# One launch of attention, soft mixture and squared-ReLU layer: transfer order at the pairs of heads, the end of the attention, and a first chunk of hidden rows that is not stacked

**Profile.** How to read it: one execution, slowest core, us unless ns; L and a number is a source line. 1 busy time by engine, 2 the same in 40 slices (tenths; PEclk the granted TensorE clock), 3 DMA queues, 4 the chain that set the end, 5 groups by cost and what they waited for, 6 DMA issues and landing times.

```text
span 405.8 us, 9594 instructions
## 1 busy us (share of the span) xinstructions
PE 368.7 (91%) x3946; PEld 274.4 (68%) x3946; DVE 219.7 (54%) x464; ACT 185.2 (46%) x517; POOL 37.0 (9%) x71
## 2 busy tenths in 40 slices
PE   2898798989868889997989999999999999999995
PEld 1576476666646633335667888888888888888884
DVE  0697869769767475314876433434344343444442
ACT  1887557567474101015575434344343443434331
POOL 2413112211221000001120000000000000000000
PEclk9999989989999989999999999999999999999998
DMA  7979958987976989999800100101010010100001
GB/s 210 311 262 354 333 216 306 333 290 254 336 272 200 368 328 374 393 387 386 328 1 2 52 0 12 41 2 52 0 40 15 0 53 0 53 0 26 27 27 52
DMA packets 37884, 67.93 MB, mean 167 GB/s; under 512 B 4560, under 2 KB 15056, under 8 KB 37840
## 3 DMA queue, kind: packets, MB, share of 16 engines
q1 hardware_dynamic: 37840, 67.31, 46.9%
HBM read 62.85 MB, written 4.46 MB: 166 GB/s over the span
## 4 chain that ended last, share of the span: by engine, by line
PE 74%; DVE 9%; ACT 7%; issue 6%; DMA 3%; SPq 0%; POOL 0%; DVEq 0%; ACTq 0%
PE bank L661 14%; PE bank L663 14%; PE bank L662 14%; PE bank L548 4%; PE bank L636 4%; PE bank L379 4%; PE bank L576 4%; PE bank L356 3%; PE bank L366 3%; ACT p_sb L679 2%; PE bank L424 2%; DMA q_sb<-qT 1%; PE bank L432 1%; PE bank L390 1%; PE bank L399 1%
## 5 line engine op out<-in xcount | busy, mean ns | idle before, releaser
L661 PE MATMUL bank<-w_hi,h_hi 128*128 128x512 f32 x272 | 107.3, 394 | 0.7 <-DVE h_lo L1042 0.7
L662 PE MATMUL bank<-w_lo,h_hi 128*128 128x512 f32 x272 | 106.3, 391 | 0.0
L663 PE MATMUL bank<-w_hi,h_lo 128*128 128x512 f32 x272 | 106.1, 390 | 0.0
L781 ACT ACTIVATE relu_sb<-bank 128x512 f32<-128x512 f32 (+1 forms) x72 | 41.3, 573 | 105.3 <-PE bank L636 105.3
L1040 DVE CAST h_hi<-sq_sb 128x512 fp32r<-128x512 f32 (+1 forms) x72 | 29.7, 412 | 103.7 <-ACT sq_sb L785 103.7
L663 PEld LDWEIGHTS bank<-w_hi,h_lo 128*128 128x128 f32 x272 | 51.0, 188 | 11.1
L661 PEld LDWEIGHTS bank<-w_hi,h_hi 128*128 128x128 f32 x272 | 51.1, 188 | 9.6 <-DVE h_lo L1042 1.1
L662 PEld LDWEIGHTS bank<-w_lo,h_hi 128*128 128x128 f32 x272 | 51.4, 189 | 8.1
L679 ACT ACTIVATE p_sb<-p_sb,stat 128x128 f32<-128x128 f32 x128 | 49.7, 391 | 13.7 <-DVE stat L807 13.6
L1042 DVE TENSOR_TENSOR h_lo<-sq_sb,h_hi 128x512 fp32r<-128x512 f32 (+1 forms) x72 | 47.8, 663 | 2.5
L785 ACT ACTIVATE sq_sb<-relu_sb 128x512 f32<-128x512 f32 (+1 forms) x72 | 43.8, 608 | 2.3
(11 more groups left out here) (137 smaller groups left out, 365.3 us busy)
## 6 DMA issues: line engine op xcount, KB each, us to landing
w<-w SPq DMA_DIRECT2D x10, 2048.0 KB, 11.6
v_sb<-v SPq DMA_DIRECT2D x16, 640.0 KB, 6.2
w<-w SPq DMA_DIRECT2D x20, 512.0 KB, 11.4
k_sb<-kT SPq DMA_DIRECT2D x16, 336.0 KB, 5.7
y<-y_sb SPq DMA_DIRECT2D x17, 256.0 KB, 2.0
q_sb<-qT SPq DMA_DIRECT2D x16, 256.0 KB, 5.6
w_in<-w_in SPq DMA_DIRECT2D x4, 1024.0 KB, 14.3
w_raw<-w_out SPq DMA_DIRECT2D x4, 1024.0 KB, 14.4
```

Source lines behind the costliest of these rows:

```text
L661: pe.matmul(y[:], hh, wh, start=(f == 0), stop=False, skip_group_check=True)
L662: pe.matmul(y[:], hh, wl, start=False, stop=False, skip_group_check=True)
L663: ins = pe.matmul(y[:], hl, wh, start=False, stop=(f == 15), skip_group_check=True)
L781: act.activation(relu_sb[j % 2][:, 0:2 * w], bank[4 + j % 3][:, 0:2 * w], ACT.Relu).then_inc(s_relu, 1)
```

**Starting point.**

| what | value |
|---|---|
| time, median of 2 runs | 406.67 us (406.51 to 406.83) |
| the profiled execution's own time | 407.57 us |
| span of the profiled execution | 405.8 us |
| PE (TensorE matmul) busy | 368.7 us, 91% |
| DVE (VectorE) busy | 219.7 us, 54% |
| ACT (ScalarE) busy | 185.2 us, 46% |
| chain that ended last, by engine | PE 74%, DVE 9%, ACT 7%, issue 6%, DMA 3% |
| line 781, ReLU, 128x512, mean | 573 ns |
| line 785, Square, 128x512, mean | 608 ns |
| line 1040, high part of h, mean | 412 ns |
| line 1042, low part of h, mean | 663 ns |
| lines 661 to 663, the matmuls into y | 816 matmuls, 390 to 394 ns each, overlapping |

**Task.**

```python
# attention: 4 batches, 8 heads, 512 local and 32 global tokens, head width 64
s_g = scale * q_g @ k_all.T ; out_g = sm(s_g) @ v_all
s_ll = where(|i - j| <= 32, scale * q_l @ k_l.T, -1e9) ; s_lg = scale * q_l @ k_g.T
out_l = sm(concat(s_lg, s_ll)) @ concat(v_g, v_l)
x = concat(out_g, out_l) as [2176, 512]
# soft mixture: 8 experts, 4 slots each, F = 1024
logits = x @ phi
d = softmax(logits, over tokens) ; slot_input = d.T @ x
slot_out[e] = relu(slot_input[e] @ w1[e]) @ w2[e]
c = softmax(logits, over slots) ; x = c @ slot_out
# last layer, F = 2048
h = relu(x @ w_in) ; y = (h * h) @ w_out
```

**Patch.**

- SyncE issues keys and queries of both units of a pair before it waits for value buffers. The weight of the pair follows when the transposes of the unit two before have ended, then both units' values. Half of the eighth weight is issued with the seventh.
- At the end of the attention, three units' logits go behind the last transposes, the last `xT` copy moves from VectorE to ScalarE, and 5 `keep_warm` transposes go.
- The first chunk's `up` uses no stack: `up_first` makes six matmuls of 32 rows out of `g4` and a new tile `c_first`. For it c is turned with four copies in place of three.
- GpSimd alone writes `g_stack` (for chunk 1 on) and makes one quarter of the first `w_out` part's high half; ScalarE and VectorE no longer copy into the stack.
- The first ReLU, Square and split go in halves. `gated(1)` moves from ahead of the first y matmuls to behind the first group. `keep_warm` counts are 5 and 7 in place of 12 and 6.
- Buffers of queries and keys are laid out in another order, so that half the eighth weight fits under those that are freed last.

```diff
-            for u in range(NU + 2):
-                if u < NU:
-                    queries_keys(u)
...
-                if (i := turn_of(u, 4, 2, NEARLY)) is not None:
-                    weight(pieces[i])
-                if 1 <= u <= NU:
-                    values(u - 1)
...
+            for i in range(NEARLY):
+                u = 4 + 2 * i
+                for n in (u, u + 1):
+                    if n < NU:
+                        queries_keys(n)
+                sp.wait_ge(s_tr, 2 * (u - 2) + 1)
+                weight(pieces[i])
+                if u == NU:
+                    sp.wait_ge(s_gqk, NG - 1)
+                    sp.wait_ge(s_scores, NU - 2)
+                    half_of_second(pieces[7], 0)
+                for n in (u - 1, u):
+                    if n < NU:
+                        values(n)
 
             sp.wait_ge(s_gqk, NG)
             sp.wait_ge(s_scores, NU)
-            weight(pieces[7])
+            half_of_second(pieces[7], 1)
...
+            hi, _, raw = (part[:, 2:4, :] for part in w_part(0))
+            pool.wait_ge(s_h1, 4)
+            pool.wait_ge(l_wout[0], 16)
+            pool.tensor_copy(hi, raw).then_inc(s_whip, 1)
+            pool.wait_ge(s_whip, 1)
             for f in range(4):
-                pool.wait_ge(s_ghi, f + 1)
-                for i in range(4):
-                    cols = slice(512 * f + 128 * i, 512 * f + 128 * i + 128)
-                    ins = pool.tensor_copy(g_stack[32:64, cols], g4[f % 2][32 * i:32 * i + 32, 0, :])
-                ins.then_inc(s_gsp, 1)
+                pool.wait_ge(s_glo, f + 1)
+                for r, part in enumerate((0, 0, 1)):
+                    for i in range(4):
+                        cols = slice(512 * f + 128 * i, 512 * f + 128 * i + 128)
+                        ins = pool.tensor_copy(g_stack[32 * r:32 * r + 32, cols], g4[f][32 * i:32 * i + 32, part, :])
+                    ins.then_inc(s_gsp, 1)
+                    pool.wait_ge(s_gsp, 3 * f + r + 1)
...
-                if step == NU:
-                    pe.wait_ge(s_xts, NU - 1)
-                    for u in range(NU - NP, NU - 1):
-                        logit_rows(bank[2], u)
...
+            for u in range(NU - NP, NU - 1):
+                logit_rows(bank[2], u)
...
-            keep_warm(bank[0], 5)
...
-            keep_warm(bank[7], 12)
+            keep_warm(bank[7], 5)
...
+            def up_first(j):
+                pe.wait_ge(s_glo, j // 2 + 1)
+                if j >= 2:
+                    pe.wait_ge(s_relu, j - 1)
+                for n, (gp, cp) in enumerate(((0, 0), (0, 1), (1, 0))):
+                    for f in range(2):
+                        i = 2 * (j % 2) + f
+                        rows = slice(32 * i, 32 * i + 32)
+                        ins = pe.matmul(bank[FIRST_BANKS[i]][:, 0:256], g4[j // 2][rows, gp, :], c_first[rows, cp, :],
+                                        start=(n == 0), stop=(n == 2))
+                ins.then_inc(s_up, 1)
...
             up(0)
             up(1)
-            gated(1)
-            keep_warm(bank[7], 6)
-            first_up = {1: 2, 2: 3, 5: 4, 6: 5, 9: 6, 10: 7, 11: 8, 13: 9, 15: 10}
+            keep_warm(bank[7], 7)
+            first_up = {2: 2, 3: 3, 5: 4, 6: 5, 9: 6, 10: 7, 11: 8, 13: 9, 15: 10}
...
-                    if k == 0 and f in (3, 7):
-                        gated(f // 4 + 2)
+                    if k == 0 and f in (0, 3, 7):
+                        gated(f // 4 + (f > 0) + 1)
...
+            act.wait_ge(s_xt, NU)
+            act.copy(xT[(NU - 1) % XB][:], bank[5][:]).then_inc(s_xts, 1)
...
-            g_first(0)
-            for j in range(NUP):
+            act.wait_ge(s_up, 1)
+            act.activation(relu_sb[0][:, 0:256], bank[FIRST_BANKS[0]][:, 0:256], ACT.Relu).then_inc(s_arelu, 1)
+            act.wait_ge(s_arelu, 1)
+            act.activation(sq_sb[0][:, 0:256], relu_sb[0][:, 0:256], ACT.Square).then_inc(s_asq, 1)
...
+            w_low(dve, 0, 0)
+            hi, lo, sq = h_hi[0][:, 0, :], h_lo[0][:, 0, :], sq_sb[0][:, 0:256]
+            dve.wait_ge(s_asq, 1)
+            dve.tensor_copy(hi, sq).then_inc(s_ahi, 1)
+            dve.wait_ge(s_ahi, 1)
+            dve.tensor_tensor(lo, sq, hi.bitcast(F32), ALU.subtract).then_inc(s_alo, 1)
```

More of the change, by code:

```diff
@@ L70, in build @@
         phi = put("phi", [128, NC, SLOT])
+        c_first = at("c_first", [128, 2, 256], F32R, top[0])
         logits = put("logits", [128, NT, SLOT])
@@ L97, in build @@
         QB, KB, VB, PB, XNB, XB = 3, 4, 3, 3, 6, 4
-        q_sb = [put(f"q_sb{i}", [128, SL]) for i in range(QB)]
-        k_sb = [put(f"k_sb{i}", [128, KW]) for i in range(KB)]
-        qg_sb = [put(f"qg_sb{i}", [128, 2, 2 * SG]) for i in range(2)]
+        q_of, k_of, qg_of = {}, {}, {}
+        for units in ((NU - 4, NU - 3), (NU - 2, NU - 1)):
+            for u in units:
+                k_of[u % KB] = put(f"k_sb{u % KB}", [128, KW])
+            for i in {u % QB for u in units if u > NU - 4} - q_of.keys():
+                q_of[i] = put(f"q_sb{i}", [128, SL])
+            g = units[0] // 2 % 2
+            qg_of[g] = put(f"qg_sb{g}", [128, 2, 2 * SG])
+            if units[1] == NU - 3:
+                top[0] = area_a + WS // 2
+        q_sb, k_sb, qg_sb = ([of[i] for i in range(n)] for of, n in ((q_of, QB), (k_of, KB), (qg_of, 2)))
         v_of = {i: put(f"v_sb{i}", [128, NWIN, 128]) for i in ((NU - 3) % VB, (NU - 2) % VB, (NU - 1) % VB)}
@@ L117, in build @@
         hT = put("hT", [128, F1 // 128, 128])
-        g4 = [at(f"g4_{i}", [128, 2, 128], F32R, top[0] - F1 * 4 + 1024 * i) for i in range(2)]
+        g4 = [at(f"g4_{i}", [128, 2, 128], F32R, top[0] - F1 * 4 + 1024 * i) for i in range(4)]
         c_arg = put("c_arg", [128, NT, SLOT])
-        c_rep = [put(f"c_rep{i}", [128, 4, 3, SLOT]) for i in range(2)]
-        c_repg = put("c_repg", [128, 3, SLOT])
+        c_rep = [put(f"c_rep{i}", [128, 4, 4, SLOT]) for i in range(2)]
+        c_repg = put("c_repg", [128, 4, SLOT])
         assert top[0] <= nc.sbuf_usable_end, (top[0], nc.sbuf_usable_end)
@@ L167, in build @@
         s_o, s_os, s_oT, s_oTs = sem("s_o"), sem("s_os"), sem("s_oT"), sem("s_oTs")
-        s_g, s_ghi, s_glo, s_gsa, s_gsp, s_gs = (sem(n) for n in ("s_g", "s_ghi", "s_glo", "s_gsa", "s_gsp", "s_gs"))
+        s_g, s_ghi, s_glo, s_gsp = (sem(n) for n in ("s_g", "s_ghi", "s_glo", "s_gsp"))
+        s_arelu, s_asq, s_ahi, s_alo, s_whip, s_wlop = (sem(n) for n in ("s_arelu", "s_asq", "s_ahi", "s_alo", "s_whip", "s_wlop"))
         s_whi = sem("s_whi")
@@ L188, in build @@
         NUP = 8 * len(chunks)
+        FIRST_BANKS = [4, 5, 6, 1]
         def w_part(i):
@@ L196, in w_low @@
             hi, lo, raw = (part[:, rows, :] for part in w_part(i))
-            eng.wait_ge(s_whi, 2 * i + half + 1)
+            eng.wait_ge(s_whi, 2 * i + half + (i == 0))
             eng.tensor_tensor(lo, raw, hi.bitcast(F32), ALU.subtract).then_inc(s_wlo[i], 1)
@@ L229, in weight, with half_of_second @@
                 sp.dma_start(w_sb[p][:], t[p[0]][p[1]].rearrange("(c p) f -> p c f", p=128)).then_inc(l_w[p], 16)
+            def half_of_second(p, i):
+                sp.dma_start(w_sb[p][:, 4 * i:4 * i + 4, :], t["w2"][p[1]][512 * i:512 * i + 512, :]
+                             .rearrange("(c p) f -> p c f", p=128)).then_inc(l_w[p], 16)
             sp.dma_start(mask[:], t["mask"]).then_inc(l_mask, 16)
             sp.dma_start(ident[:], t["ident"]).then_inc(l_const, 16)
-            for u in range(NU + 2):
-                if u < NU:
-                    queries_keys(u)
-                if u == 1:
-                    sp.dma_start(fold[:], t["fold"]).then_inc(l_late, 16)
-                    sp.dma_start(phi[:], t["phi"].rearrange("(c p) s -> p c s", p=128)).then_inc(l_late, 16)
-                if (i := turn_of(u, 4, 2, NEARLY)) is not None:
-                    weight(pieces[i])
-                if 1 <= u <= NU:
-                    values(u - 1)
+            queries_keys(0)
+            queries_keys(1)
+            sp.dma_start(fold[:], t["fold"]).then_inc(l_late, 16)
+            sp.dma_start(phi[:], t["phi"].rearrange("(c p) s -> p c s", p=128)).then_inc(l_late, 16)
+            values(0)
+            for u in (2, 3):
+                queries_keys(u)
+                values(u - 1)
+            for i in range(NEARLY):
[12 more added lines that the diff above has]
+                        values(n)
             sp.wait_ge(s_gqk, NG)
             sp.wait_ge(s_scores, NU)
-            weight(pieces[7])
+            half_of_second(pieces[7], 1)
             def half_weight(p, i):
@@ L572, in second @@
                         if hf == 0 and c == 0:
-                            pe.wait_ge(l_w[p], 16)
+                            pe.wait_ge(l_w[p], 32 if p == pieces[7] else 16)
                         if hf == 1 and c % 2 == 0:
@@ L590, in turn_c @@
                 for j in range(4):
[L591 removed]
```

(84 more changed lines are left out.)

**Estimate beforehand.** The prediction took TensorE, or what feeds it, to bound all three changed places. Gains of 3.2 us (last layer), 1.1 us (end of attention) and 1.3 us (start) sum to 5.6 us, giving 401.1 us, range 397.5 to 404.8.

**Outcome.** Run time went up by 2.0%.

The changed kernel is slower: its ratio to the kernel before is 1.0205, with a 95% interval of 1.0148 to 1.0262. Executions of one kernel differ by some per cent, and every ratio here compares only those within 1.5% of the fastest of their kernel, while the medians are over all. The median of its 11 runs is 419.11 us (414.34 to 424.54), and that of 10 runs of the kernel before 409.88 us (406.51 to 412.61).

What follows compares the result with a forecast made beforehand.

Steps and rivals of the forecast that it cites:

- gain at the start: Start of the attention: sixth unit's queries, landing at 34.99 us, issued some 8 us sooner, end a wait; 1.3 us gain.
- the rest of the attention: Attention between its start and end: no transfer on its chain, so no gain expected.
- The way to the other side: Weights a step later put 2 MB ahead of values, whose waits outweigh the keys' gain; 408 us; slower by over 2%: 0.02.
- The other half of that sentence: Experts: their saturated transfers end later and hold up the shorter last layer; part of the 408 us case.
- The last layer: Last layer: 2.2 us gained before the first y matmul, 2.0 us idle taken back, 1.0 us extra work; together 3.2 us.
- Gain ahead of the first y matmul: Last layer's start: stack copies skipped and four operations halved, so y matmuls start near 190.0, not 192.24 us; 2.2 us gain.
- Idle time behind it: First chunk, behind the first y matmul: of 2.4 us TensorE idle in waits for copies and splits, 2.0 us come back.
- the work behind it: First chunk: eight `up_first` cost TensorE 0.8 us more if row strips run side by side, 3 if not; 1.0 taken.
- The end of the attention: End of attention: 0.66 us of logits moves into a wait, 0.70 us `xT` copy leaves VectorE's queue; about 1.1 us gain.

**Why the prediction was wrong.**

**What was forecast, and the main cause.** Forecast was a gain of 5.6 us, to 401.1 us; the kernel became 2% slower, with a median of 419.11 us against 409.88 us. The main cause is the wait that the change puts ahead of each 2 MB weight. SyncE now issues the weight only when the transposes of the unit two before have ended, 3.4 to 4.7 us ahead of both units' values, and all go through one queue. With only this wait taken away, and all else as changed, the kernel took 407.73 us, a ratio to the kernel before of 0.9908 (0.9866 to 0.9950), where the changed kernel has 1.0205 (1.0148 to 1.0262). The new transfer order put alone into the kernel before made the whole loss, 421.75 us and 1.0258.

**How the late weight costs.** Before, the weight of a pair went out 8.0 us or more ahead of the next values, the seventh at 108.58 us, 15.6 us ahead of the last ones. After, the seventh goes out at 128.67 us with half of the eighth behind it, and the last values, issued at 132.16 us, land 10.58 us later. PE waits for them and is busy 4.40 of 11 us; then it runs ten microseconds at a granted clock of 0.52. Between the end of the seventh global group and the last logits the profile lost 8.8 us to this (21.4 us in place of 12.6). Over the whole attention it lost 16.7 us, of which TensorE was idle 8.7 us more and busy 8.1 us more with the same work, at a mean granted clock of 0.91 in place of 0.98: about half of the price of the waits was paid behind them. The Trainium skill, "DMA: Bandwidth & Descriptors", section "Queues, rings and completion order", says that each transfer engine consumes its descriptors in ring order; by that rule a transfer pays for what was issued just ahead of it, and the trace agrees: the same 640 KB land in 4.2 us at best and in 10.6 us behind 3 MB.

**The second path, through GpSimd.** In the earlier pairs the late values delayed something else: GpSimd waits for them and repeats them before it scales the next unit's keys. Keys of the sixth unit whose issue was moved from 28.59 to 19.75 us were scaled at 37.03 us, behind values that landed at 35.66, and the score matmuls that started at 35.27 us before started at 37.88. Three such waits of 2.4, 3.35 and 3.84 us stand in the profile, each with a granted clock of 0.72 over the six microseconds around and behind it (37 to 43, 73 to 79, 109 to 115 us). With GpSimd scaling both keys of a pair ahead of the values the kernel took 411.94 us, ratio 1.0011, though the weights still left only 3.4 to 5.7 us ahead of the values. With the last unit's values alone put ahead of the weight it still had 1.0143, since the experts took back part of the gain (40.6 us against 38.5). Which of the two places costs more is not settled: by their profiles this step took 11.8 us out of the attention, and GpSimd's new order 8.9 us, while by the ratios GpSimd's order gained more.

**The step that failed.** The forecast read that the queries landing at 34.99 us headed the chain, that their issue was moved ahead, and counted 1.3 us of gain at the start; the score matmuls that wait for them started 2.6 us later instead. It expected nothing in the rest of the attention, because that had no transfer on its chain. Both are one error: it priced the transfers that the change moves ahead, and not what stands in front of the ones it leaves behind. That no transfer was on the chain showed only that the slack had been enough with the weight 8 us and more ahead. It also followed the keys only to their landing, and not through GpSimd, the engine that touches them next. This part fails even without the late weight: with the wait ahead of the weight taken away the same keys, issued at 20.22 us, were scaled at 35.47 us, behind values that landed at 34.11, and their score matmuls started at 36.32 us, still 1.1 us later than before.

**The way to the other side** was named: 2 MB ahead of the values, whose waits in several pairs cost more than the keys gain, and 408 us. The mechanism was right, the price too low (the ratio of 1.0205 is 8.4 us on the median of 409.88 us; 408 us is 1.3 us above the 406.67 us that the forecast started from), and being slower by over 2% got a chance of 0.02. The 406.67 us were the median of two runs, 3.2 us below the median of ten; this moves the absolute times of the forecast down, and did not cause the miss. The lines to price it by were there: 2 MB at the 384 GB/s that a full stretch of the trace before shows are 5.5 us by estimate, while the values of the last unit landed 4.3 us after issue (124.21 to 128.53 us), and GpSimd was done with them at 129.82 us, 0.7 us ahead of their first matmul. The other half of that sentence, experts held up by late weights, showed as soon as the attention was faster while the weights stayed late: with both values ahead of each weight the experts took 42.2 us where the changed kernel took 38.5 at the same granted clock (0.96), and the total was 411.05 us, ratio 0.9998.

**The last layer gave about 1 us in place of 3.2 us.** Gain ahead of the first y matmul: 2.2 us forecast, 1.9 us measured (4.35 us from the split of G to that matmul before, 2.45 us after). Idle time behind it: 2.0 us forecast to come back, 2.2 us did (2.38 us idle in 27.8 before, 0.19 us in 28 after). But the work behind it grew by 3.1 us, where 1.0 us was counted. First, the unstacked first chunk: six matmuls on strips of 32 rows took 0.55 us where the two stacked ones took 0.24, and over the six pieces of `up` behind the first y matmul that makes 1.9 us. Second, the term that was left out: the second group of G moved from ahead of the first y matmul, where TensorE was waiting anyway, to behind it, where it costs 1.2 us (209.93 - 208.27 us, less two matmuls into y at 0.23 us). Together 2.2 - 1.9 - 1.2 = -0.9 us, and the stretch from the first y matmul to the issue of the last store did go from 209.96 to 210.88 us. The kernel with the new transfer order alone, which keeps the old last layer, has 209.97 us there, and the changed kernel with the old order 210.92 us. That the stretch to the end of the span still went from 213.6 to 213.3 us comes from the last store, which ended 2.4 us after its issue in place of 3.6 us; why was not tested.

**The end of the attention** was forecast at 1.1 us. With the old transfer order put back, from the last local matmuls with values to the last logits it took 134.22 - 128.87 = 5.35 us where the kernel before took 137.84 - 131.78 = 6.06 us (ends of both), 0.7 us of gain, and from the same start up to the slot inputs 13.57 against 14.08 us, 0.5 us. The copy on VectorE is gone from that chain; the term was about twice too large, and what filled the rest was not tested.

**All of the rest together**: with the old transfer order put back the ratio is 0.9876 (0.9766 to 0.9985), so the other parts of the change do make the kernel faster, by 1.2% within a wide interval; the forecast for them was 4.3 of 406.67 us, 1.1%. That the two agree is in part luck: the stages above account for 1.5 to 1.7 us, 0.4%, which also lies in the interval.

**Open**: whether issuing the keys early is worth anything. Without the wait ahead of the weight the new order has 0.9908 (0.9866 to 0.9950) and the old order 0.9876, and their intervals overlap. In the profiles the attention took 142.0 us with the new order without the wait, and 133.1 us with the old order, but the second is of the fastest of six runs.

**What to carry to other kernels.**

When transfers share one queue, a change of order must be priced for every transfer that ends up behind a large one: put the bytes in front of it over the full rate, and compare with the slack between its landing and its use, also where no transfer is on the chain. Count the granted clock behind each new wait too: here it cost about as much as the waits. Large transfers with a late deadline belong into the queue's idle time as early as their place is free; made later "to get out of the way" they stand ahead of the next urgent one, and made later still they miss their own deadline, as the experts showed. Work that is moved out of a wait into a full stretch has to be counted in full. And follow a load to the engine that prepares it: if that engine takes it behind another load in program order, its early arrival is worth nothing.

**What the runs showed that was not expected.**

- Matmuls on 32-row strips do run side by side, and still saved little. The first two pieces of the unstacked `up` (line 668), twelve matmuls of 256 columns on four strips, took 0.57 us until the next matmul started (204.61 to 205.18), and a later piece, six on two strips, took 0.55 us. In both the matmuls start in three rounds, four or two at a time: the second round 0.22 us behind the first, the third 0.11 us behind the second. The Trainium skill, "TensorEngine Tiling (Array Packing)", section "Key Properties", says that tiles operate independently and in parallel, and this trace agrees. So the number of rounds counts and not that of matmuls, and about 0.2 us of the 0.55 us pass between the first two rounds and again between the last round and the next 128-row matmul. Two 96-row ones took 0.24 us in all. Why the two gaps are there was not tested.
- PE ran at half speed longer than expected behind one wait: granted 0.52 over the whole of 144 to 154 us, though it was busy 9.71 of those 10 us (and 4.40 of the 11 us before them, when the clock stood at 0.97); the 24 matmuls of one global group took 2.96 us there against 1.63 us.
- GpSimd's casts into the stack took 500 ns in the mean as it wrote all of it alone in the changed kernel, against 297 ns before, but the median is 290 ns against 288: some took up to 1285 ns. This delayed nothing that the chain shows.
- The runs of the kernel before spread from 405.78 to 416.85 us over these comparisons, and ten runs of a changed kernel left an interval of 0.3 to 0.5 per cent to either side.
